# One attention unit as 128 consecutive rows: whole-unit loads and stores, and loops written out

### Which function is being tuned?

```python
# q, k, v: [B=4, H=8, S=576, D=64]; everything is float32
for each batch, head and chunk of 64 tokens:               # 9 chunks in a sequence
    attn = exp(scale * q k^T - rowmax); attn /= rowsum + 1e-9
    out  = attn @ v
x = out.transpose(0, 2, 1, 3).reshape(2304, 512)           # token-major
x = (x @ w_a) * (x @ w_b) @ w_out                          # F = 1536
h = x @ w_in                                               # F = 2048
g = (a0 + a1 h + a2 h^2 + a3 h^3) / (1 + |b0||h| + |b1| h^2 + 1e-6)
result = g @ w_out2                                        # [2304, 512]
```

### Which lines change?

A unit becomes 128 consecutive rows of (batch, sequence). Unit u holds chunks 2u and 2u + 1, counted over all batches. As a sequence has nine chunks, two of the 18 units (4 and 13) straddle two batches; they still take two DMAs per tensor (`loads`, `straddles`). The others take one DMA of 128 tokens x 8 heads x 64 values. Since the number of DMAs of a unit now varies, `landed` counts what a semaphore is to reach. The store goes to 128 consecutive rows. Every hardware loop becomes a Python loop, so that its turns are emitted one after the other; what is done in them, and in which order, stays.

```diff
-    def by_token(x, batch, c):
-        return x[batch, :, bass.ds(c * CH, CH), :].rearrange("h s d -> s h d")
-
-    out_v = out.rearrange("(bp bb c s) n -> c bp bb s n", bp=B // 2, bb=2, c=NCH)
+    def by_token(x, chunk, n):
+        batch, c = divmod(chunk, NCH)
+        return x[batch, :, c * CH:(c + n) * CH, :].rearrange("h s d -> s h d")
+
+    def straddles(unit):
+        return (2 * unit) % NCH == NCH - 1
+
+    def loads(unit):
+        return 2 if straddles(unit) else 1
+
+    def landed(slot, unit):
+        return 16 * sum(loads(n) for n in range(slot, unit + 1, RING))
...
-            def load(x, dst, c, p, loaded):
-                for bb in range(2):
-                    sp.dma_start(dst[bb * CH:(bb + 1) * CH, :].rearrange("p (h d) -> p h d", h=H),
-                                 by_token(x, 2 * p + bb, c)).then_inc(loaded, 16)
...
+            def load(x, dst, unit, loaded):
+                n = loads(unit)
+                rows = P // n
+                for i in range(n):
+                    sp.dma_start(dst[i * rows:(i + 1) * rows, :].rearrange("p (h d) -> p h d", h=H),
+                                 by_token(x, 2 * unit + i, 2 // n)).then_inc(loaded, 16)
+
+            def load_qk(unit):
+                if unit >= RING:
+                    sp.wait_ge(qkT_done, unit - RING + 1)
+                for x, dst in zip((q, k), qk_raw(unit % RING)):
+                    load(x, dst, unit, qk_loaded[unit % RING])
...
-            with sp.Fori(1, MERGED // 2 + 1) as j:
-                for n in range(2 * RING):
-                    load_v((j, n // RING - 1), n % RING)
-                    load_qk((j, n // RING), n % RING)
...
+            for unit in range(2 * RING, UNITS):
+                load_v(unit - RING)
+                load_qk(unit)
...
-                sp.dma_start(out_v[u // 2, u % 2], y[:, u // UPT, u % UPT * D:(u % UPT + 1) * D]).then_inc(stored, 16)
+                sp.dma_start(out[u * P:(u + 1) * P, :], y[:, u // UPT, u % UPT * D:(u % UPT + 1) * D]).then_inc(stored, 16)
...
-                    pe.wait_ge(qk_loaded[slot], 64 * (turn + 1))
+                    pe.wait_ge(qk_loaded[slot], 2 * landed(slot, i))
...
-            with pe.Fori(0, GROUPS1 // 2 - 1) as j:
+            for j in range(GROUPS1 // 2 - 1):
                 for k2 in range(2 * SPG1):
                     plain(2 * j + 1 + k2 // SPG1, k2 % SPG1, 1 - k2 // SPG1)
```

More of the change, by code:

```diff
@@ L197, in _, with load_v @@
         def _(sp):
-            def load(x, dst, c, p, loaded):
-                for bb in range(2):
-                    sp.dma_start(dst[bb * CH:(bb + 1) * CH, :].rearrange("p (h d) -> p h d", h=H),
-                                 by_token(x, 2 * p + bb, c)).then_inc(loaded, 16)
[L204 to L222, removed]
+            def load(x, dst, unit, loaded):
[9 more added lines that the diff above has]
+                    load(x, dst, unit, qk_loaded[unit % RING])
+            def load_v(unit):
+                if unit >= RING:
+                    sp.wait_ge(av_done, unit - RING + 1)
+                load(v, v_raw(unit % RING), unit, v_loaded[unit % RING])
             def load_piece1(g, i, wait):
@@ L237, in _ @@
             for i in range(RING):
-                load_qk(0, i, False)
-            load_v(0, 0, False)
+                load_qk(i)
+            load_v(0)
             for i in range(RING):
@@ L242, in _ @@
                 load_piece1(0, 2 * i + 1, False)
-                load_qk(1, i)
+                load_qk(RING + i)
                 if i < 2:
-                    load_v(0, i + 1, False)
-            with sp.Fori(1, MERGED // 2 + 1) as j:
-                for n in range(2 * RING):
-                    load_v((j, n // RING - 1), n % RING)
-                    load_qk((j, n // RING), n % RING)
-            for slot in range(RING):
-                load_v(UNITS // RING - 1, slot)
+                    load_v(i + 1)
+            for unit in range(2 * RING, UNITS):
+                load_v(unit - RING)
+                load_qk(unit)
+            for unit in range(UNITS - RING, UNITS):
+                load_v(unit)
             sp.dma_start(coef[:, 0:4], a.partition_broadcast(P)).then_inc(coef_loaded, 16)
@@ L257, in _ @@
                 load_piece1(1, i, True)
-            with sp.Fori(2, GROUPS1) as g:
+            for g in range(2, GROUPS1):
                 for i in range(PPG1):
@@ L327, in times_v @@
                     pe.wait_ge(attnT_copied, 2 * (i - 2))
-                    pe.wait_ge(v_loaded[v_slot], 32 * (v_turn + 1))
+                    pe.wait_ge(v_loaded[v_slot], landed(v_slot, RING * v_turn + v_slot))
                     if 4 in stages:
@@ L508, in _ @@
             pe.wait_ge(w_ready, 2 * G1)
-            with pe.Fori(0, MERGED // 2) as j:
+            for j in range(MERGED // 2):
                 for r in range(2 * RING):
@@ L605, in merged_block @@
                                        ps[:, (2, 0, 1, 2)[c], 0:TILE]).then_inc(part_copied, 1)
-            with act.Fori(0, MERGED // 2) as j:
+            for j in range(MERGED // 2):
                 for r in range(2 * RING):
@@ L640, in _ @@
                     split(PPG1 + i, i % RAWS, 1, i)
-            with act.Fori(0, GROUPS1 // 2 - 1) as j:
+            for j in range(GROUPS1 // 2 - 1):
                 for k2 in range(1, 2 * SPG1 + 1):
@@ L766, in gate1 @@
                                         ALU.subtract).then_inc(g_ready, 1)
-            with dve.Fori(0, MERGED // 2) as j:
+            for j in range(MERGED // 2):
                 for r in range(2 * RING):
@@ L816, in _ @@
                     split(PPG1 + i, i % RAWS, 1, i)
-            with dve.Fori(0, GROUPS1 // 2 - 1) as j:
+            for j in range(GROUPS1 // 2 - 1):
                 for k2 in range(1, 2 * SPG1 + 1):
```

### What does the profiler show before the change?

One profiled execution on the slowest core, in us unless ns is written; L12 is line 12 of the kernel. 1 busy time (PEld: TensorE's weight loads), 2 busy tenths in 40 slices (PEclk: granted clock), 3 DMA queues, 4 the chain that ended last, 5 costly groups with the idle time before them and its releaser, 6 DMA issues.

```text
span 966.4 us, 14313 instructions
## 1 busy us (share of the span) xinstructions
PE 928.9 (96%) x5776; PEld 880.3 (91%) x5776; DVE 597.9 (62%) x860; ACT 439.0 (45%) x654; POOL 1.7 (0%) x9
## 2 busy tenths in 40 slices
PE   8999999999999999999999999999999999999970
PEld 7899989999999999999999999999999999999950
DVE  4655563433343343333354799878998999989860
ACT  4555553221211121221133588776666666666620
POOL 0000000000000000000000000000000000000000
PEclk9999999999999999999999999999999999999995
DMA  8744312010010000000011001100110010001111
GB/s 191 168 102 98 76 45 66 23 34 12 22 33 12 23 24 21 22 23 22 18 39 33 1 12 34 33 12 12 33 34 12 7 38 23 1 3 47 49 49 50
DMA packets 72574, 37.55 MB, mean 39 GB/s; under 512 B 58436, under 2 KB 64580, under 8 KB 72516
## 3 DMA queue, kind: packets, MB, share of 16 engines
q1 hardware_dynamic: 72516, 36.71, 14.4%
HBM read 31.98 MB, written 4.72 MB: 38 GB/s over the span
## 4 chain that ended last, share of the span: by engine, by line
PE 93%; SPq 2%; DVE 1%; DMA 1%; issue 0%; ACT 0%; DVEq 0%; ACTq 0%
PE ps L373 54%; PE ps L498 20%; PE ps L416 13%; PE ps L292 2%; PE ps L334 2%; PE ps L316 2%; SPq L200 2%; DMA y<-in_k 1%; SPq L233 0%; DVE y L836 0%; PE ps L288 0%; DVE tmp L846 0%; DVE tmp L865 0%; DVE tmp L859 0%; DVE tmp L856 0%
## 5 line engine op out<-in xcount | busy, mean ns | idle before, releaser
L373 PE MATMUL ps<-x_hi,w_hi 128*128 128x384 f32 (+1 forms) x960 | 322.7, 336 | 0.6 <-issue 0.5
L373 PE MATMUL ps<-x_hi,w_lo 128*128 128x384 f32 (+1 forms) x960 | 321.6, 335 | 0.0
L373 PE MATMUL ps<-x_lo,w_hi 128*128 128x384 f32 (+1 forms) x960 | 321.3, 335 | 0.0
L373 PEld LDWEIGHTS ps<-x_hi,w_hi 128*128 128x128 f32 x960 | 180.3, 188 | 3.7 <-issue 0.8
L373 PEld LDWEIGHTS ps<-x_lo,w_hi 128*128 128x128 f32 x960 | 180.3, 188 | 1.7
L373 PEld LDWEIGHTS ps<-x_hi,w_lo 128*128 128x128 f32 x960 | 180.2, 188 | 0.0
L762 DVE TENSOR_TENSOR tmp<-ps,tmp 128x384 f32<-128x384 f32 x72 | 40.2, 558 | 196.9 <-ACT tmp L621 188.3
L621 ACT COPY tmp<-ps 128x384 f32<-128x384 f32 x62 | 29.7, 479 | 257.9 <-PE ps L373 257.9
L498 PE MATMUL ps<-w_lo,g_hi 128*128 128x512 f32 x288 | 112.9, 392 | 0.0
L498 PE MATMUL ps<-w_hi,g_lo 128*128 128x512 f32 x288 | 112.2, 392 | 0.0
L498 PE MATMUL ps<-w_hi,g_hi 128*128 128x512 f32 x288 | 112.2, 389 | 0.0
(11 more groups left out here) (67 smaller groups left out, 1157.5 us busy)
## 6 DMA issues: line engine op xcount, KB each, us to landing
w_raw<-in_moe_w_out SPq DMA_DIRECT2D x26, 256.0 KB, 2.6
y<-in_q SPq DMA_DIRECT2D x36, 128.0 KB, 3.1
y<-in_k SPq DMA_DIRECT2D x36, 128.0 KB, 3.1
y<-in_v SPq DMA_DIRECT2D x36, 128.0 KB, 2.9
out<-y SPq DMA_DIRECT2D x18, 256.0 KB
w_raw<-in_moe_w_in SPq DMA_DIRECT2D x16, 256.0 KB, 3.0
w_raw<-in_moe_w_a SPq DMA_DIRECT2D x10, 256.0 KB, 2.8
w_raw<-in_moe_w_b SPq DMA_DIRECT2D x10, 256.0 KB, 2.7
```

Of the source, the lines that this page charges most:

```text
L373: last = nc.tensor.matmul(dst, left, right, start=n == 0, stop=n == 3 * len(pairs) - 1)
```

### How fast was the old version?

| | us |
|---|---|
| median of 3 runs | 967.7 (967.23 to 969.17) |
| span of the profiled execution | 966.4 |
| PE busy | 928.9 (96%) |
| DVE busy | 597.9 (62%) |
| ACT busy | 439.0 (45%) |

### What happened to the run time?

Faster: a run takes 3.0% less time than it did.

| | us |
|---|---|
| before, median of 4 runs | 967.47 (967.10 to 969.17) |
| after, median of 4 runs | 938.65 (938.14 to 939.20) |
| ratio after to before | 0.970, 95% interval 0.969 to 0.971 |
| span before, after (profiled executions) | 966.4, 936.3 |

A forecast was written before the change was run, and what follows sets the result against it. The prediction took PE plus an idle tail of queued stores after 937 us to bound the kernel: 966.4 - 25.8 (stores) - 2.0 (loads) - 0.7 (loops) = 937.9 us span, plus 1.3 to the median: 939.2 us, range 937.0 to 942.0.

The forecast's parts named there:

- the queue of stores: End of the program: stores drain at 5.2 us each after the last adds; removing this tail gives -25.8 us.
- the landing: Last store, from issue to landing: 3.0 us, the load's 2.9 plus 0.1; bounds 2.4 and 6 us.
- the bursts under PE: New stores run in bursts of sixteen engines under PE's last stage; claimed to cost nothing.
- the line through two rows: Issue price of a whole-unit load, drawn from two issue rows by number of runs: 1.05 us, saving 0.26 us a tensor.
- PE's two waits: Lead-in: PE's waits for k of units 3 and 4, 0.55 and 1.95 us; 2.0 us of the 2.5 taken as gain.
- the third wait: Lead-in: PE's 0.47 us wait for k of unit 5, worth nothing because a wait for ACT stands right behind it.
- PE's own chain of dummies: Lead-in: PE's dummy transposes were to come next once k is early; the warm-up fills PE from 2.48 to 6.6 us.
- the merged loop's turn: PE's merged loop turns once, at 82.14 us; removing that turn was claimed to save nothing.
- Stores that stay slow because of memory: Rival: 25 GB/s an engine is the cost of writing memory, so the queue stays: 965.0 us; chance 0.06 with half-way.
- The half-way case: Rival: stores get four engines in place of two, ending at some 944.3 us; chance 0.06 together with slow stores.
- Loads that gain nothing: Rival: lead-in gains nothing, as issue costs 1.2 to 1.3 us or transfers limit; 941.2 us; chance 0.15.
- Fetch stalls of straight code: Rival: PE stalls 0.74 us where new code comes in; more than 39 stalls make the kernel slower; chance 0.01.

The follow-up runs named there:

- split stores: The kernel before, with each unit stored by two DMAs of 64 rows x 512 in place of one of 2 x 64 x 512; 943.68 us.
- the loop on PE: The changed kernel with the hardware loop over groups 1 to 4 of the first MLP put back on PE alone; 938.82 us.
- the loads of 128 x 4 x 64: The changed kernel, with each whole-unit load as two DMAs of 128 partitions x 4 heads x 64 values; 938.27 us.
- the first two experiments with stores: The kernel before with each store as two of 64 rows, 943.68 us; the changed kernel with stores to 2 x 64 rows, 965.00 us.
- the repeat: The changed kernel measured once more, nothing changed; 938.41 us.

### Why was the prediction right?

**What bounds the kernel.** Right: the idle stretch behind 937 us was the largest thing to gain, and it was the queue of stores.

**The stores.** Right in mechanism, shown from both sides: the old rows with a new shape lose the tail, the new rows with the old shape bring it back. The size was 26.7 us against 25.8. The term that was off is the landing, 3.0 us in the sum and 2.0 in the trace; a store lands faster here than the load of the same shape (2.9 us), where I had added 0.1 to that. That the bursts under PE cost nothing was right: PE's busy time is unchanged, and from the first block of the first MLP to the last adds only the loop's 0.8 us went.

**The loads.** Right in direction, 2.6 us against 2.0, and just outside of the upper bound of 2.5, by less than profiles differ among themselves. The first block starts at 34.45 and 33.83 in the two profiles with the old loads and loops (before, and with split stores), and between 31.33 and 32.26 in the five with whole-unit loads and this lead-in (both profiles of the changed kernel, the stores of 2 x 64 and 4 x 32 rows, the loop on PE), so the gain lies between 1.6 and 3.1 us, 2.4 between the means.

One step of it was wrong. An issue with 1024 runs was put at 1.05 us by the line through two rows; the cheapest take 0.37 to 0.57 us. The line took the number of runs for the cause, and the loads of 128 x 4 x 64 show that the count of partitions is. I had named 0.60 as the lower end, and it is lower still. That the sum came near even so was in part luck: issued one behind the other in the lead-in, most whole-unit loads took 0.86 to 1.15 us each, about the 1.05 assumed, though the same shape goes in 0.37 us elsewhere. SP was done with k of unit 3 at 10.40 in place of 14.17, 3.8 us sooner where I had 2.3, and with k of unit 4 at 18.02 in place of 20.43, 2.4 us sooner where I had 2.6:

```profile
16.53 1.49 SPq L210 DMA_DIRECT2D y<-in_k  x2
```

The transfers went at 217 GB/s, inside the 201 to 256 I had allowed, and k lands before PE needs it. The upper bound was the sum of PE's two waits, 2.5 us. From unit 0's transposes to unit 3's PE went from 11.08 to 10.36 us, to unit 4's from 7.26 to 5.10, and to the first block from 9.44 to 9.32. That is 3.0 us, as small idle times at the seams went with the waits, and the warm-up took 0.4 us longer. That the third wait was worth nothing was right: 0.47 us went, and the wait for ACT behind it grew from 0.32 to 0.66. What came next once k was early was not only PE's own chain of dummies, as forecast: from 15.9 us on it is ACT and DVE.

**The loops.** 0.76 us between the first block and the last adds, against 0.7; the experiment gives 0.6 for the turn. That leaves nothing for the merged loop's turn, as forecast, though no run put that loop back by itself, and straight code has no new stalls.

**The median.** The span was forecast at 937.9 and is 936.3. The median stands 2.3 us above it, where 1.3 was carried over from before: the profiled execution took 938.14 us, 1.8 over its span, and was 0.5 below the median. The two misses, 1.6 and 1.0 us, partly cancel: 939.2 against 938.65. That closeness is luck.

**The rivals.** Stores that stay slow because of memory: refuted by the first two experiments with stores. The half-way case exists as a kernel, and took 946.1 where I had 944.3. Loads that gain nothing: refuted. Fetch stalls of straight code: no new gap. There is one gap of PE behind "issue" between 34 and 937 us, 0.74 us ahead of the first product with `g`. The kernel before has the same one, which the prediction overlooked when it named the loop's turn as the only one; here are after and before. What it waits for stays open.

```profile
140.34 0.74 issue
```

```profile
142.95 0.73 issue
```

### What carries over to other kernels?

Look at where the chain stops before looking at what it holds: a DMA queue that drains after the last compute isn't in any engine's busy share. A steady DMA share at a small multiple of one sixteenth is a sign that few engines carry the transfers, as it was here. Then look at the leading dimension of the destination (2 gave a share of 0.13, 4 gave 0.26, 64 and 128 no such limit; the source was the same in all of them), and write the view so that it is large, even at the price of another assignment of rows to tiles. Where the rows are to stay, two stores of 64 rows each took most of the gain, 24 of 29 us. Where many small loads are issued one behind the other, it paid here to give each all 128 partitions.

### What did the runs show that was not expected?

- The issue of a DMA of 64 partitions costs more than one of 128: 0.47 to 0.60 against 0.33 us for rows of 2 KB, 0.60 against 0.37 us for 256-byte runs, although it has half the runs or as many.
- A wait of PE can cost more than its length. In the profile of the kernel with loads of 64 partitions, PE stood idle for 1.87 us, and its granted clock was then 0.50, the lower of its two levels (1.2 GHz), for about three microseconds:

```profile
29.00:30.00 1.00, 0.04 (x1) 1.00 0.77 174
30.00:31.00 1.00, 1.00 (x12) 0.93 0.89 202
31.00:32.00 1.00, 1.00 (x12) 0.50 0.83 189
...
33.00:34.00 1.00, 1.00 (x6) 0.50 0.78 176
34.00:35.00 1.00, 1.00 (x29) 0.86 0.89 205
```

  The product with v behind the wait took 1.69 in place of 1.09 us. From it to the first block it was 4.7 us, where the changed kernel took 3.2, so 1.5 us more went at the low clock, behind a wait of 1.9. The first block began at 35.28, 0.9 us later than the expected 34.4. This execution took 941.71 us, the other three of the same kernel 940.35 to 940.96. In the kernel before, PE waited 1.95 us, and the granted clock stayed at 1.00 there.
- The 22 warm-up transposes took between 4.2 and 5.0 us from one profile to the next (4.28 before, 4.68 after, 4.96 in the repeat); in the windows from 2 us on the granted clock is 1.00 in these three. That moves the whole lead-in by up to 0.8 us, and is as large as the loop's share of the change. Why it varies stays open.
